# Attention with a new order of steps, weight loads spread over its steps, and masks made by fewer operations

## The edit

- On TensorE, `to_tokens` of the step three back comes right behind the scores and ahead of the value products and transposes, where it was last. On VectorE, the copy of its result comes behind the bias instead of ahead of it, and one step sooner (three back, not four).
- The weight loads go out on ScalarE's queue every fourth step from step 0 to step 28: eight of them, with the two that SyncE's queue brought (`w1_c` and a block of `w_in`).
- Queries and keys of the first two tiles are placed together in memory and come as a transfer of their own. `phi` is loaded behind the first four transfers of queries, keys and values.
- The two constants come in one transfer on ScalarE's queue, and the masks take six operations after they are there, five before, where fifteen came after.

```diff
@@ sync
-            sp.dma_start(n_i[:, 0, :], n_global.bitcast(I32).partition_broadcast(P)).then_inc(consts_in, 16)
-            sp.dma_start(n_i[:, 1, :], n_local.bitcast(I32).partition_broadcast(P)).then_inc(consts_in, 16)
-            load_qk(0, 0)
-            sp.dma_start(phi_s[:, :, :], phi.rearrange("(c p) s -> p c s", p=P)).then_inc(phi_in, 16)
             if windowed:
+                sp.dma_start(qkv_s[0][:, 0:FIRST], qkv[0, :, 0:FIRST]).then_inc(first_in, 16)
+                sp.dma_start(qkv_s[0][:, FIRST:V_AT], qkv[0, :, FIRST:V_AT]).then_inc(qk_in[0], 16)
                 load_v(0, 0)
                 load_qk(0, 1)
                 load_v(0, 1)
+                load_phi()
...
-                    if k == 2:
-                        sp.dma_start(w1_c[:, :, :], w1_v[4]).then_inc(w1_c_in, 16)
-                    elif k == 4:
-                        load_win(2)
@@ vector
+                own(dve.memset(drop[:, :], masked))
+                dve.wait_ge(far_iota, 1)
+                dve.wait_ge(iotas, 3)
+                own(dve.tensor_scalar(dist0[:, :], rel0[:, :], 0.0, far, ALU.is_lt, ALU.mult))
+                own(dve.tensor_tensor(rel0[:, :], rel0[:, :], dist0[:, :], ALU.max))
+                own(dve.tensor_scalar(dist[:, :], rel[:, :], 0.0, far, ALU.is_lt, ALU.mult))
+                own(dve.tensor_tensor(rel[:, :], rel[:, :], dist[:, :], ALU.max))
+                own(dve.memset(rel[:, at_g], far))
+            dve.wait_ge(consts_in, 16)
             own(dve.tensor_copy(n_f[:, :, :], n_i[:, :, :]))
             if windowed:
...
+                own(dve.tensor_scalar(drop0[:, :], col[:, :], ng, masked, ALU.is_ge, ALU.mult))
+                own(dve.scalar_tensor_tensor(drop0[:, :], rel0[:, :], nl, drop0[:, :], ALU.is_ge, ALU.mult))
+                own(dve.tensor_scalar(dist0[:, :], rel0[:, :], nl, None, ALU.min))
+                own(dve.tensor_scalar(drop[:, at_g], col[:, 0:GLOB], ng, masked, ALU.is_ge, ALU.mult))
+                own(dve.scalar_tensor_tensor(drop[:, :], rel[:, :], nl, drop[:, :], ALU.is_ge, ALU.mult))
+                own(dve.tensor_scalar(dist[:, :], rel[:, :], nl, None, ALU.min))
...
                 def step(b, s, prev):
-                    if s >= 4 or prev:
-                        copy_nat(*before(b, s, 4))
                     if s < STEPS:
                         bias_scores(b, s)
+                    if s >= 3 or prev:
+                        copy_nat(*before(b, s, 3))
                     if (s >= 2 or prev) and s < STEPS + 2:
                         copy_xt(*before(b, s, 2))
@@ scalar
+            act.dma_start(n_i[:, :, :].rearrange("p a b -> p (a b)"), n_both.bitcast(I32).partition_broadcast(P)).then_inc(consts_in, 16)
...
+                def load_early(n):
+
+                    if n < 4:
+                        act.dma_start(w1_s[n][:, :, :], w1_v[n]).then_inc(w1_in[n], 16)
+                    elif n == 4:
+                        act.dma_start(w2_s0[:, :, :], w2_v[0]).then_inc(w2_in[0], 16)
+                    elif n == 5:
+                        act.dma_start(w2_pre[:, :, :], w2_v[1]).then_inc(w2_in[1], 16)
+                    elif n == 6:
+                        act.dma_start(w1_c[:, :, :], w1_v[4]).then_inc(w1_c_in, 16)
+                    elif n == 7:
+                        act.dma_start(win_c[0][:, :], w_in[2 * P:3 * P, :]).then_inc(win_in, 16)
+
                 for s in range(STEPS):
                     step(0, s, False)
-
-                    if s % 2 == 1:
...
+                    if s % 4 == 0:
+                        load_early(s // 4)
                 for b in range(1, BATCH):
                     for s in range(STEPS):
                         step(b, s, True)
+                        if s % 4 == 0:
+                            load_early((b * STEPS + s) // 4)
@@ tensor, scores
-                if i0 == 0:
+                if b == 0 and v == 0:
+                    pe.wait_ge(first_in, 16)
+                elif i0 == 0 or (b == 0 and v == 1):
                     pe.wait_ge(qk_in[p % 2], b * 32 + 16 * (p // 2 + 1))
@@ tensor, step
                 if s < STEPS:
                     scores(b, s)
+                if s >= 3 or prev:
+                    if s == 3 and not prev:
+                        pe.wait_ge(phi_in, 16)
+                    to_tokens(*before(b, s, 3))
                 if (s >= 2 or prev) and s < STEPS + 2:
                     weigh_values(*before(b, s, 2))
                 if (s >= 1 or prev) and s < STEPS + 1:
                     transpose_probs(*before(b, s, 1))
-                if s >= 3 or prev:
-                    if s == 3 and not prev:
-                        pe.wait_ge(phi_in, 16)
-                    to_tokens(*before(b, s, 3))
```

More of the change, by code:

```diff
@@ L40 @@
 FAR = P - HALF
-Q_AT, K_AT = 0, SEQ
-V_AT = K_AT + P + (TILES - 1) * KW
+FIRST = 3 * P + KW
+V_AT = SEQ + P + (TILES - 1) * KW
 QKV_W = V_AT + (2 * TILES - 1) * P
@@ L57, with q_col, build @@
 HD = D // 2
+def q_col(i):
+    return i * P if i < 2 else FIRST + (i - 2) * P
 def k_cols(i):
-    return (K_AT, P) if i == 0 else (K_AT + P + (i - 1) * KW, KW)
-def build(nc, windowed, qkv, n_global, n_local, phi, w1, w2, w_in, w_out, out):
+    if i == 0:
+        return 2 * P, P
+    return (3 * P if i == 1 else FIRST + (TILES - 2) * P + (i - 2) * KW), KW
+def build(nc, windowed, qkv, n_both, phi, w1, w2, w_in, w_out, out):
     ctx = ExitStack()
@@ L171, in build @@
         col = at(REG_C, "col", [P, P])
-        keep = at(REG_C, "keep", [P, KW])
         drop = at(REG_C, "drop", [P, KW])
@@ L175, in build @@
         rel0 = at(REG_C, "rel0", [P, P])
-        loc0 = at(REG_C, "loc0", [P, P])
-        glb0 = at(REG_C, "glb0", [P, P])
         drop0 = at(REG_C, "drop0", [P, P])
@@ L204, in build @@
         phi_in = sem("phi_in")
+        first_in = sem("first_in")
         iotas = sem("iotas")
@@ L316, in load_v, with load_phi @@
                 sp.dma_start(qkv_s[n][:, V_AT:QKV_W], qkv[k * 2 + n, :, V_AT:QKV_W]).then_inc(v_in[n], 16)
-            sp.dma_start(n_i[:, 0, :], n_global.bitcast(I32).partition_broadcast(P)).then_inc(consts_in, 16)
-            sp.dma_start(n_i[:, 1, :], n_local.bitcast(I32).partition_broadcast(P)).then_inc(consts_in, 16)
-            load_qk(0, 0)
-            sp.dma_start(phi_s[:, :, :], phi.rearrange("(c p) s -> p c s", p=P)).then_inc(phi_in, 16)
+            def load_phi():
+                sp.dma_start(phi_s[:, :, :], phi.rearrange("(c p) s -> p c s", p=P)).then_inc(phi_in, 16)
             if windowed:
+                sp.dma_start(qkv_s[0][:, 0:FIRST], qkv[0, :, 0:FIRST]).then_inc(first_in, 16)
+                sp.dma_start(qkv_s[0][:, FIRST:V_AT], qkv[0, :, FIRST:V_AT]).then_inc(qk_in[0], 16)
                 load_v(0, 0)
@@ L333, in _ @@
                         load_v(k, n)
-                    if k == 2:
-                        sp.dma_start(w1_c[:, :, :], w1_v[4]).then_inc(w1_c_in, 16)
-                    elif k == 4:
-                        load_win(2)
-            else:
+            else:
+                load_qk(0, 0)
+                load_phi()
                 load_v(0, 0)
@@ L473, in _ @@
             own(dve.memset(run_neg, 3.0e38))
-            dve.wait_ge(consts_in, 32)
+            far, masked = 1.0e9, MASKED / SCALE
+            at_g = slice(FAR, FAR + GLOB)
+            if windowed:
+                own(dve.memset(drop[:, :], masked))
[7 more added lines that the diff above has]
+            dve.wait_ge(consts_in, 16)
             own(dve.tensor_copy(n_f[:, :, :], n_i[:, :, :]))
@@ L615, in _ @@
                         step(b, s, True)
-                for s in range(STEPS, STEPS + 3):
+                for s in range(STEPS, STEPS + 2):
                     step(LAST, s, True)
@@ L1196, in scores @@
                         rows = slice(a * DH, (a + 1) * DH)
-                        at_q = Q_AT + (i0 + m) * P
+                        at_q = q_col(i0 + m)
                         if w == P or (b == 0 and v < TILES // 2):
@@ L1314, in unit @@
                             last = pe.matmul(bank[2 * a + j // 4][:, (j % 4) * P:(j % 4 + 1) * P],
-                                             q[rows, Q_AT + i * P:Q_AT + (i + 1) * P], q[rows, at_k:at_k + P])
+                                             q[rows, q_col(i):q_col(i) + P], q[rows, at_k:at_k + P])
                     last.then_inc(scores_ready, 1)
@@ L1591 @@
     vt = v.reshape(BATCH, PAIRS, 2, SEQ, DH).transpose(0, 1, 3, 2, 4).reshape(BATCH * PAIRS, SEQ, P)
-    cols = [qt, kt[:, :, 0:P]]
+    cols = [qt[:, :, 0:2 * P], kt[:, :, 0:P]]
     for i in range(1, TILES):
+        if i == 2:
+            cols.append(qt[:, :, 2 * P:])
         cols += [kt[:, :, i * P - PREV:i * P - PREV + FAR], kt[:, :, 0:GLOB], kt[:, :, i * P - PREV + FAR:(i + 1) * P]]
@@ L1601 @@
     arrays = {
-        "qkv": qkv, "n_global": np.asarray(n_global).reshape(1, 1), "n_local": np.asarray(n_local).reshape(1, 1),
```

(1 more changed line is left out.)

## What the kernel has to compute

```python
keep = is_global | is_local
dist = np.where(is_global & ~is_local, float(n_local), np.abs(rel))
scores = scale * np.matmul(q, k.transpose(0, 1, 3, 2)) - slopes[:, None, None] * dist
scores = np.where(keep, scores, -1e9)
a = softmax(scores); x = np.matmul(a, v)          # as (3072, 512)
logits = x @ phi
slot_input = softmax(logits, axis=0).T @ x
slot_out[e] = np.maximum(slot_input[e] @ w1[e], 0) @ w2[e]
x = softmax(logits, axis=1) @ slot_out
out = np.maximum(x @ w_in, 0) ** 2 @ w_out
```

## Baseline

| what | before |
|---|---|
| median time | 531.03 us |
| the profiled execution's own time | 530.53 us |
| its span in the profile | 528.8 us |
| TensorE busy (products) | 490.1 us, 93% |
| VectorE, ScalarE, GpSimd busy | 364.9, 345.7, 94.4 us |
| 20 to 60 us: DMA busy, rate | full, 403 to 406 GB/s |
| 120 to 160 us: DMA busy, rate | 0.54, 176 GB/s |
| 120 to 160 us: TensorE busy | 37.78 of 40 us |

### One profiled run, no edit

The page is one execution under the profiler, slowest core; times in us unless marked ns, Lnnn a source line. Parts: engine busy times, 40 slices in busy tenths (PEclk is TensorE's granted clock), DMA queues, the critical chain, the costliest instruction groups (busy, mean ns, idle before and its releaser), DMA issues.

```text
span 528.8 us, 12778 instructions
## 1 busy us (share of the span) xinstructions
PE 490.1 (93%) x4573; PEld 400.9 (76%) x4573; DVE 364.9 (69%) x1027; ACT 345.7 (65%) x758; POOL 94.4 (18%) x223
## 2 busy tenths in 40 slices
PE   2699979999999999779999999999999999999997
PEld 1466657666666663323678999999999999999996
DVE  5687665777767666122798997776877777767783
ACT  1778866778787751001798987677776777767750
POOL 1454442544444432320000000000000000000000
PEclk9999997999999999989999999999999999999999
DMA  6699994454564469999300010100101101011011
GB/s 245 227 405 410 399 409 162 160 215 148 168 201 162 136 224 376 402 387 387 136 0 29 13 42 1 40 20 20 40 0 40 40 0 40 0 40 40 0 41 40
DMA packets 24587, 77.24 MB, mean 146 GB/s; under 512 B 2528, under 2 KB 2528, under 8 KB 21984
## 3 DMA queue, kind: packets, MB, share of 16 engines
q1 hardware_dynamic: 20352, 64.10, 33.0%
q10 hardware_dynamic: 4192, 12.58, 6.3%
HBM read 70.39 MB, written 6.29 MB: 145 GB/s over the span
## 4 chain that ended last, share of the span: by engine, by line
PE 63%; ACT 9%; DVE 8%; DMA 7%; POOL 5%; issue 4%; SPq 3%; DVEq 0%; ACTq 0%; POOLq 0%
PE bank L1536 14%; PE bank L1535 14%; PE bank L1537 14%; ACT probs L969 8%; POOL probs L430 5%; PE bank L1507 4%; SPq L380 3%; PE bank L1216 3%; DMA qkv_s<-qkv_dram 3%; DMA wo_raw<-w_out_dram 3%; DVE probs L521 2%; PE bank L1256 2%; PE bank L1204 1%; PE bank L1461 1%; PE bank L1441 1%
## 5 line engine op out<-in xcount | busy, mean ns | idle before, releaser
L969 ACT ACTIVATE probs<-probs,nmax 128x232 f32<-128x232 f32 (+1 forms) x192 | 88.6, 462 | 52.6 <-DVE nmax L521 52.6
L430 POOL TENSOR_SCALAR probs<-probs,rden 128x232 f32<-128x232 f32 (+1 forms) x192 | 82.5, 448 | 108.9 <-DVE rden L530 108.9
L1535 PE MATMUL bank<-t_hi,s_hi 128*128 128x256 f32 x352 | 98.7, 280 | 0.0
L1536 PE MATMUL bank<-t_lo,s_hi 128*128 128x256 f32 x352 | 98.6, 280 | 0.0
L1537 PE MATMUL bank<-t_hi,s_lo 128*128 128x256 f32 x352 | 98.5, 280 | 0.0
L1083 ACT ACTIVATE g_s<-bank 128x1024 f32<-128x1024 f32 x48 | 49.0, 1023 | 30.5 <-PE bank L1507 30.5
L521 DVE CUSTOM_DVE_ANT_0 probs<-bank,bias 128x232 f32<-128x232 f32 (+1 forms) x192 | 61.6, 376 | 9.4 <-PE bank L1204 6.4
L1112 ACT ACTIVATE s_hi<-s 128x512 fp32r<-128x512 f32 x88 | 55.1, 626 | 19.1 <-DVE s L904 14.7
L1216 PE MATMUL bank<-ident,probs 128*128 128x128 f32 x352 | 57.0, 291 | 11.2 <-POOL probs L430 9.8
L1535 PEld LDWEIGHTS bank<-t_hi,s_hi 128*128 128x128 f32 x352 | 66.5, 189 | 0.0
L1536 PEld LDWEIGHTS bank<-t_lo,s_hi 128*128 128x128 f32 x352 | 66.4, 189 | 0.0
(11 more groups left out here) (192 smaller groups left out, 1010.6 us busy)
## 6 DMA issues: line engine op xcount, KB each, us to landing
qkv_s<-qkv_dram SPq DMA_DIRECT2D x16, 1028.0 KB, 7.6
qkv_s<-qkv_dram SPq DMA_DIRECT2D x16, 704.0 KB, 4.2
w_s<-w_dram ACTq DMA_DIRECT2D x5, 2048.0 KB, 12.8
w_s<-w_dram SPq DMA_DIRECT2D x15, 512.0 KB, 8.7
out_dram<-o_stage SPq DMA_DIRECT2D x24, 256.0 KB, 2.0
w_a<-w_dram SPq DMA_DIRECT2D x9, 512.0 KB, 7.1
wo_raw<-w_out_dram SPq DMA_DIRECT2D x4, 1024.0 KB, 13.8
w_pre<-w_dram ACTq DMA_DIRECT2D x1, 2048.0 KB, 29.4
```

Of the source, the lines that this page charges most:

```text
L430: last = pool.tensor_scalar(probs[:, v % 2, m, a, 0:w], probs[:, v % 2, m, a, 0:w], rden[:, v % 2, m, a:a + 1], 1.0, ALU.mult, ALU.mult)
L969: act.activation(probs[:, v % 2, m, a, 0:w], probs[:, v % 2, m, a, 0:w], ACT.Exp, bias=nmax[:, v % 2, m, a:a + 1], scale=-1.0, accum_out=d ...
L1535: pe.matmul(OUT[n], hi, W_HI[n](at_f), start=(c == 0 and f == 0 and n in (0, 2, 4, 5)), stop=False, skip_group_check=True)
L1536: pe.matmul(OUT[n], hi, W_LO[n](at_f), start=False, stop=False, skip_group_check=True)
```

## Measured

The kernel now needs 2.9% less time.

| what | before | after |
|---|---|---|
| median time | 530.59 us (530.13 to 531.1, 4 runs) | 514.88 us (514.65 to 516.06, 4 runs) |
| span of the profiled execution | 528.8 us | 512.9 us |
| TensorE busy | 490.1 us, 93% | 488.4 us, 95% |

The ratio is 0.9708, 95% interval 0.9689 to 0.9727: 15.7 us faster.

What follows compares the result with a forecast made beforehand. The prediction took attention to be bound by a loop of latencies, with TensorE close behind. Order 12, loads 5 and start 3 sum to 20 us off 530.59 us: 511 us forecast, range 503 to 520.

Steps and rivals of the forecast that it cites:

- The bound: Attention stage: paced by a loop of latencies from scores round to the next scores, with TensorE close behind.
- the stall that went: Attention at 76 us: the wait on late queries and keys, with a half-speed clock after it, should go.
- Order: Attention steps: token transposes behind scores, their copy behind the bias; 3.8 to about 3.5 us a step, 12 us.
- Loads: Attention: weights spread over 28 steps remove the stall on late queries and keys and the half-speed clock, 5 us.
- Start: Kernel start: masks release the first bias; earlier mask work and first transfer let it start about 3 us sooner.
- The later stage: Expert stage: attention's end triggers its transfers, so it should shift whole; no gain or loss of its own.
- The way to the other side: Attention: token transposes wait for VectorE's copy, 0.3 us in each of 48 steps, to about 534 us; slower given 0.02.

## Looking back

### Why the prediction was right, and where its terms were off

**The bound.** The prediction said that attention was paced by a loop of latencies (scores, bias, exponentials, normalise, transposes, token transposes, scores) with TensorE close behind. This held. Four more transposes a step cost the kernel after 0.46 us a step, and the kernel before only 0.21; TensorE was busy 58.98 of 63 us before and 62.60 after, in the stretch from 108 to 171 us. The Trainium skill, "Perfetto Trace Analysis", section "Identifying the Most-Contended Engine", states that busy time of matmuls is no good measure of how near TensorE is to its limit. Against the slack of this loop it was good here: the idle 6% are 0.20 to 0.24 us of a step of 3.7 us, and the added work found 0.25. How near the products themselves are to TensorE's peak no run here shows.

**The main cause.** The largest part of the 15.7 us is the new order. With spread loads and new start but the old order, the kernel took 523.24 us, against 514.88 with all three, and attention's last step came 8.6 us later. TensorE's work in a step is the same, 3.49 us busy before and 3.47 after; what went is its idle time, 0.20 us a step, now 0.02. Moving the token transposes off the way from the transposes to the next scores lets TensorE work through: in the 63 us from 108 to 171 us the waits of its weight loads for normalised probabilities shrink from 7.0 to 1.2 us, and the chain of work that ended last holds 79% of TensorE instead of 25%. Next come the stall that went (about 5 us) and the start (3.5 us).

**Order, forecast 12 us, measured 8.6.** This is the term that was mis-sized. The step before was taken as 3.8 us (24 steps in 92 us of trace), but steps 20 to 47 lasted 3.68 us each, so these 92 us hold 25. The step after, forecast at 3.5, was 3.50. That end was right for a reason that was only partly so: what was thought to be left, a wait for copies of transposed probabilities, fell from 4.7 to 1.8 us in those 63 us and is not what holds it. TensorE's own work does. The 3.3 us of it in a step, read from six us behind a stall, were too few: its busy time was 3.49 us a step already before the change. With that, a step could not gain more than 0.20 us, about 9 us in 44 steps.

**Loads, forecast 5 us, measured 5.** The stall and the low clock went, as forecast. Spread loads alone cut steps 17 to 19 from 12.21 to 7.27 us and the granted clock stayed at full speed there. Of these 4.9 us 3.9 were left at attention's last step, and the whole kernel was 3.0 us faster (0.9944, interval 0.9919 to 0.9969). Which of the two did it, the slower rate of weight loads on ScalarE's queue or the 2 MB block that no longer stands in SyncE's queue just ahead of the queries and keys, was not separated.

**Start, forecast 3 us, measured 3.5.** It passed through to the end: the new start alone made the kernel 0.65% faster, 3.4 us.

**The later stage, forecast to shift whole.** It gave back 0.8 us: attention ended 16.7 us sooner, the last layer started 15.9 us sooner. The loss falls into one stretch. The third transposes of the combine weights start at 209.40 us instead of 226.08, still 16.7 us ahead, and the second hidden layer's products at 224.54 instead of 240.23, 15.7 ahead. There the granted clock was 0.69 in 206 to 216 us, behind TensorE's waits for VectorE (three of 1.33 us); before it was 0.83 in the stretch that answers to it (222 to 232 us). The work there is the same in both and no wait of TensorE is longer, so the longer spell at the low clock accounts for that 1.0 us, of which 0.2 come back later. Why the spell was longer was not shown. With TensorE kept busy there the clock stayed at 1.00 and 64 products took 7.02 instead of 8.67 us, but the filling work cost at least as much as it brought.

**The way to the other side.** The prediction named it: token transposes that wait for VectorE's copy. It is real, and the change avoids it by its other half. With VectorE's order left as it was and TensorE's changed, the kernel took 524.93 us, and TensorE waited for that copy; with VectorE's changed and TensorE's left, VectorE waited for the token transposes instead, and it took 561.95 us.

**Adding up.** 12 + 5 + 3 were forecast, and 8.6 + 5.0 + 3.5 less 0.4 measured in attention, 16.7 us. But the parts depend on each other: the order alone was worth about 5 us (524.87 against 529.43, ratio 0.9904), since faster steps reached the late transfer sooner and waited longer for it (13.88 us for steps 17 to 19 instead of 12.21). The sum was near only because all three were made together. It was 20 us and 15.7 were measured: the order's term was 3.4 too high, and the later stage, put at nothing, gave back 0.8.

### What to carry to other kernels

Where engines hand work round a loop with in-order queues, put work that nobody waits for behind what starts the next turn, and move it on both sides of its hand-over; with one side alone moved this kernel was 2% and 9% slower than with both. Read slack from the idle time in a step of an engine that should be busy, and check it by adding work. Look at times by step: a slowdown of 0.2 us a step removed a 4.5 us stall here, so the total hid it. Prefetches that fill the queues (402 GB/s here) delay the transfer that is needed next (16.47 us instead of 7.6), and faster steps wait longer for it.

### What the hardware showed that was not expected

- The granted clock fell after TensorE waited for the queries and keys: it was 1.00 from 76 to 78 us, when TensorE was busy 0.38 of 2 us, then 0.50 from 78 to 80 us, and still 0.50, the level of 1.2 GHz, from 80 to 84 us, when it was busy again (27 products in 4 us, 50 in the kernel after). Against the kernel after, 23 products were missing at the low level alone, and 31 in the 4 us with the wait.
- One wrong half of an order cost 47 us: no engine was given more work, the in-order queues only waited for each other (561.95 against 514.88 us; TensorE busy 50.74 of 63 us instead of 62.60).
- More work made part of the kernel faster. With 0.38 us more of GpSimd's work in each step, steps 17 to 19 took 7.74 us instead of 12.21. The late queries and keys landed no sooner (79.1 us, 78.28 before), but they were needed 2.5 us later, TensorE waited 0.4 us for them instead of 2.4, and its clock did not fall.
